# Attention: two masked blocks of exponentials are added before turning

## The edit

A query with place r in its tile uses of the tile before the keys at places over r, and of its own tile those at places up to r. The two masked blocks of exponentials of a tile therefore never overlap, and VectorE adds them into one block (`merge_group`). TensorE turns this one block where it turned two, 12 turns for a pair where there were 22. ScalarE copies the turned block of both heads as it is (`PTa`), and VectorE copies it multiplied by a mask of zeros and ones, which leaves the keys of the tile before (`PTm`). The sum over values is then the whole block times the values of the own tile, plus the masked block times the difference of the values, former tile less own tile. GpSimd forms that difference once for each pair (`step_values`), and the copy of the weighed sums out of PSUM (`take_x`) goes from VectorE to ScalarE. The declarations of the semaphores are left out below.

```diff
@@ -93,9 +93,10 @@
 STEPS = PAIRS * GROUPS
 FIRST_STEADY = 2 * GROUPS - 1
-KEYS_OF = (((0, 0, 2),), ((1, 1, 2), (2, 2, 1)), ((2, 3, 1), (3, 3, 2), (4, 4, 2), (5, 5, 1)))
 A_TURN, A_SUM = 4, 6
 A_BLOCKS = 2 * T - 1
+STRICT = T - 1
+SUMMED_TILES = ((0, 1), (2,), (3, 4, 5))
 
 BLOCK_OF = [(t, j) for t in range(T) for j in range(t + 1)]
@@ -141,7 +142,7 @@
         sb("keep_w_in", [P, KT * FF - DUOS * S - KT * DM])
         with ExitStack() as st:
-            PTa = sb("PTa", [P, 2, A_BLOCKS * P], F32, st)
+            PTa, PTm = sb("PTa", [P, 2, T, P], F32, st), sb("PTm", [P, 2, STRICT, P], F32, st)
             woT = sb("w_oT_raw", [P, KT, EK * P], F32, st)
         with ExitStack() as st:
@@ -181,7 +182,9 @@
             NMa, RSa = [sb(n, [P, 2, 2, T], F32, st) for n in ("NMa", "RSa")]
             RIa = sb("RIa", [P, 2, T], F32, st)
-            sb("spare", [P, 1444], F32, st)
+            dva = [sb(f"dva{s}", [P, 2, STRICT, D], F32, st) for s in range(2)]
+            prev = sb("prev", [P, P], F32, st)
+            sb("spare", [P, 1444 - 4 * STRICT * D - P], F32, st)
             qd = [sb(f"qd{s}", [P, S], F32, st) for s in range(2)]
             sb("spare_x", [P, 32], F32, st)
...
@@ -364,6 +367,7 @@
             nc.gpsimd.memset(win[:, :], 0.0)
             nc.gpsimd.memset(sinks[:, :], 0.0).then_inc(s_["sinks_zeroed"], 1)
+            nc.gpsimd.memset(prev[:, :], 1.0)
             step(nc.gpsimd.memset(causal[:, :], 0.0))
             nc.gpsimd.affine_select(out=ident[:, :], in_=ident[:, :], compare_op=ALU.not_equal, fill=1.0, base=0,
@@ -380,6 +384,17 @@
             nc.gpsimd.affine_select(out=win1[:, P:BLK], in_=win1[:, P:BLK], compare_op=ALU.is_ge, fill=MASKED, base=0,
                                     pattern=[[-1, SINK]], channel_multiplier=1).then_inc(s_["consts"], 1)
+            nc.gpsimd.affine_select(out=prev[:, :], in_=prev[:, :], compare_op=ALU.is_gt, fill=0.0, base=0,
+                                    pattern=[[-1, P]], channel_multiplier=1).then_inc(s_["prev_ready"], 1)
+
+            def step_values(p):
+
+                s = p % 2
+                pool.wait_ge(v_in[s], 32 * (p // 2 + 1))
+                if p >= 2:
+                    pool.wait_ge(s_["weighed"], GROUPS * (p - 1))
+                nc.gpsimd.tensor_tensor(dva[s][:, :, :, :], va[s][:, :, 0:STRICT, :], va[s][:, :, 1:T, :], ALU.subtract)\
+                    .then_inc(s_["values_stepped"], 1)
 
             def split_strip(i):
@@ -425,11 +440,18 @@
             for kt in range(KT):
                 nc.gpsimd.tensor_scalar(w_inH[:, kt, 0:HF], w_inS[:, kt, 0:HF], 1.0, 0.0, ALU.mult, ALU.add).then_inc(s_["w_in_high"], 1)
+            gather_sinks(0)
+            step_values(0)
             for p in range(PAIRS):
-                gather_sinks(p)
+                if p:
+                    if p + 1 < PAIRS:
+                        step_values(p + 1)
+                    gather_sinks(p)
                 if 1 <= p <= KT:
                     split_x(p - 1)
                 split_strip(p)
+                if p == 0:
+                    step_values(1)
                 scale_x(p)
 
@@ -509,11 +531,24 @@
 
                 p, g = divmod(i, GROUPS)
-                act.wait_ge(s_["turned"], 2 * i + 1)
                 if p:
-                    act.wait_ge(s_["weighed"], GROUPS * (p - 1) + min(g + 1, GROUPS - 1) + 1)
-                blk, a = max(4 * g - 1, 0), P if g == 0 else 0
-                nc.scalar.activation(PTa[:, 0, blk * P:(4 * g + 3) * P], banks[:, A_TURN, a:], ACT.Copy).then_inc(s_["turned_in_act"], 1)
+                    act.wait_ge(s_["weighed"], GROUPS * (p - 1) + (1, 3, 3)[g])
+                for h in range(2):
+                    act.wait_ge(s_["turned"], 2 * i + h + 1)
+                    if h:
+                        act.wait_ge(s_["strict"], i + 1)
+                    nc.scalar.activation(PTa[:, h, 2 * g:2 * g + 2, :].rearrange("p t q -> p (t q)"), banks[:, A_TURN + h, 0:2 * P], ACT.Copy)\
+                        .then_inc(s_["turned_in_act" if h else "plain"], 1)
+
+            def take_x(p):
+
+                act.wait_ge(s_["weighed"], GROUPS * (p + 1))
+                if 2 <= p < KT + 2:
+                    act.wait_ge(s_["x_low"], p - 1)
+                elif p >= 2:
+                    act.wait_ge(s_["x_scaled"], p - 1)
+                nc.scalar.activation(xU[p % 2][:, :].rearrange("p (h n) -> p h n", h=2), banks[:, A_SUM:A_SUM + 2, 0:HALF], ACT.Copy)\
+                    .then_inc(s_["x_taken"], 1)
 
             def fused_high(i):
@@ -542,6 +577,7 @@
             fused_high(3)
             copy_group(3)
+            take_x(0)
             copy_group(4)
             for i in range(FIRST_STEADY, STEPS):
@@ -549,6 +585,8 @@
                 if i + 1 < STEPS:
                     exp_tile(i + 1, 1)
+                if i % GROUPS == 0:
+                    take_x(i // GROUPS - 1)
             def wait(name, n):
                 if n > 0:
@@ -773,14 +811,31 @@
                                                    accum_out=NMa[:, s, h, t:t + 1]).then_inc(s_["masked"], 1)
 
+            def merge_group(i):
+
+                p, g = divmod(i, GROUPS)
+                u = 1 if g == 0 else 0
+                dve.wait_ge(s_["expd"], 2 * T * p + 4 * g + 4)
+                both = Pa[p % 2][:, :, 2 * g + u:2 * g + 2, :]
+                nc.vector.tensor_tensor(both[:, :, :, BLK:WIN], both[:, :, :, BLK:WIN], both[:, :, :, 0:P], ALU.add)\
+                    .then_inc(s_["merged"], 1)
+
             def copy_group(i):
 
                 p, g = divmod(i, GROUPS)
-                dve.wait_ge(s_["turned"], 2 * i + 2)
+                u = 1 if g == 0 else 0
                 if p:
-                    dve.wait_ge(s_["weighed"], GROUPS * (p - 1) + min(g + 1, GROUPS - 1) + 1)
-                blk, a = max(4 * g - 1, 0), P if g == 0 else 0
-                nc.vector.tensor_copy(PTa[:, 1, blk * P:(4 * g + 3) * P], banks[:, A_TURN + 1, a:]).then_inc(s_["turned_in_dve"], 1)
+                    dve.wait_ge(s_["weighed"], GROUPS * (p - 1) + (1, 3, 3)[g])
+                if i == 0:
+                    dve.wait_ge(s_["prev_ready"], 1)
+                t = 2 * g - 1 + u
+                for h in (1, 0):
+                    dve.wait_ge(s_["turned"], 2 * i + 2)
+                    if h == 0:
+                        dve.wait_ge(s_["plain"], i + 1)
+                    nc.vector.tensor_tensor(PTm[:, h, t:2 * g + 1, :], banks[:, A_TURN + h, u * P:2 * P].rearrange("p (k q) -> p k q", q=P),
+                                            prev[:, :].unsqueeze(1).broadcast_to((P, 2 - u, P)), ALU.mult)\
+                        .then_inc(s_["strict" if h else "turned_in_dve"], 1)
 
             def copy_sinks(p):
@@ -841,10 +896,13 @@
             mask_group(0)
             mask_group(1)
+            merge_group(0)
             copy_group(0)
             mask_group(2)
+            merge_group(1)
             low_of_w_o()
             copy_group(1)
+            merge_group(2)
             low_of_w_in(0)
             mask_group(3)
@@ -856,11 +914,13 @@
             mask_group(5)
             fused_low(2)
+            merge_group(3)
             fused_low(3)
             copy_sinks(0)
             copy_group(3)
-            take_x(0)
+            merge_group(4)
             copy_group(4)
+            merge_group(5)
             for i in range(FIRST_STEADY, STEPS):
                 p, g = divmod(i, GROUPS)
@@ -875,8 +935,8 @@
                 if last:
                     copy_sinks(p)
-                if g == 0:
-                    take_x(p - 1)
+                if i + 1 < STEPS:
+                    merge_group(i + 1)
             def wait(name, n):
                 if n > 0:
@@ -1184,14 +1244,13 @@
 
                 p, g = divmod(i, GROUPS)
+                pe.wait_ge(s_["expd"], 2 * T * p + 4 * g + 4)
+                pe.wait_ge(s_["merged"], i + 1)
                 for h in range(2):
-                    pe.wait_ge(s_["expd"], 2 * T * p + 4 * g + 3 + h)
-                    wait("turned_in_dve" if h else "turned_in_act", i)
-                    for j in range(4):
-                        t, own = 2 * g + j // 2, j % 2
-                        if t == 0 and not own:
-                            continue
-                        last = nc.tensor.transpose(banks[:, A_TURN + h, j * P:(j + 1) * P], Pa[p % 2][:, h, t, own * BLK:own * BLK + P], ident[:, :])
+                    wait("turned_in_act", i)
+                    wait("turned_in_dve", i)
+                    for u in range(2):
+                        last = nc.tensor.transpose(banks[:, A_TURN + h, u * P:(u + 1) * P], Pa[p % 2][:, h, 2 * g + u, BLK:WIN], ident[:, :])
                     last.then_inc(s_["turned"], 1)
 
@@ -1216,12 +1275,16 @@
                 if g == GROUPS - 1:
                     pe.wait_ge(s_["sinks_in"], p + 1)
-                for key, t, n in KEYS_OF[g]:
-                    for h in range(2):
-                        at, blk = t % G3 * P, t + key
```

(15 more changed lines are left out.)

## The program it belongs to

```python
def _attn_ref(q, k, v, n_sink, window):          # n_sink 4, window 128
    scores = scale * np.matmul(q, k.transpose(0, 1, 3, 2))
    pos = np.arange(S)
    is_sink = pos[None, :] < int(n_sink)
    rel = pos[:, None] - pos[None, :]
    in_window = (rel >= 0) & (rel < int(window))
    keep = is_sink | in_window
    scores = np.where(keep, scores, -1000000000.0)
    scores = scores - np.max(scores, axis=-1, keepdims=True)
    a = np.exp(scores)
    a = a / (np.sum(a, axis=-1, keepdims=True) + 1e-09)
    return np.matmul(a, v)

def reference(**kwargs):
    attn_out = _attn_ref(**attn_kwargs)
    x = attn_out.transpose(0, 2, 1, 3).reshape(B, S, H * D)
    x = _moe_ref(x=x, **moe_kwargs)
    return _moe2_ref(x=x, **moe2_kwargs)
```

## Baseline

| What | Before |
| --- | --- |
| time, median of 3 runs | 365.9 us (365.77 to 367.11) |
| time of the profiled execution | 366.61 us |
| span of the profiled execution | 364.6 us |
| granted TensorE clock, mean | 1.000 |
| TensorE matmuls busy | 349.8 us (96%) |
| VectorE busy | 187.5 us (51%) |
| ScalarE busy | 161.5 us (44%) |
| GpSimd busy | 105.9 us (29%) |

### Profiler output for the unedited kernel

One profiled execution on the slowest core, in us unless ns is written; L12 is line 12 of the kernel. 1 busy time (PEld: TensorE's weight loads), 2 busy tenths in 40 slices (PEclk: granted clock), 3 DMA queues, 4 the chain that ended last, 5 costly groups with the idle time before them and its releaser, 6 DMA issues.

```text
span 364.6 us, 6780 instructions
## 1 busy us (share of the span) xinstructions
PE 349.8 (96%) x2510; PEld 285.0 (78%) x2510; DVE 187.5 (51%) x556; ACT 161.5 (44%) x448; POOL 105.9 (29%) x124
## 2 busy tenths in 40 slices
PE   8998999999899999999999998799999999999996
PEld 3665666666597887778878877689998889999884
DVE  3983777777614376365356574976569200255100
ACT  4871577777614556355435555551125213111111
POOL 5420777644406015501001377573004000000000
PEclk9999999999999999999999999999999999999999
DMA  8742565564231100000000034210000120000021
GB/s 265 265 153 63 184 213 186 193 210 121 65 103 32 29 2 2 1 2 0 3 2 0 7 114 130 56 34 26 2 0 0 59 82 33 2 0 2 34 81 58
DMA packets 13664, 25.62 MB, mean 70 GB/s; under 512 B 1633, under 2 KB 5825, under 8 KB 13633
## 3 DMA queue, kind: packets, MB, share of 16 engines
q1 hardware_dynamic: 13632, 25.20, 21.2%
HBM read 22.00 MB, written 3.19 MB: 69 GB/s over the span
## 4 chain that ended last, share of the span: by engine, by line
PE 83%; DVE 5%; POOL 4%; DMA 2%; ACT 2%; issue 2%; DVEq 0%; POOLq 0%
PE banks L1373 14%; PE banks L1158 11%; PE banks L1160 11%; PE banks L1159 11%; PE banks L1222 6%; PE banks L1180 6%; PE banks L1194 5%; PE banks L1262 5%; PE banks L1278 4%; PE banks L1306 3%; PE banks L1328 2%; DMA raw<-in_w_sgT 2%; PE banks L1230 2%; POOL w_sgL L444 2%; PE banks L1392 1%
## 5 line engine op out<-in xcount | busy, mean ns | idle before, releaser
L506 ACT ACTIVATE Pa<-Pa,NMa 128x260 f32<-128x260 f32 (+1 forms) x96 | 46.3, 484 | 24.0 <-DVE NMa L772 23.9
L574 ACT ACTIVATE Pb<-Pb,NM 128x128 f32<-128x128 f32 (+5 forms) x48 | 31.7, 661 | 23.5 <-DVE NM L909 23.5
L772 DVE CUSTOM_DVE_ANT_0 Pa<-banks,win 128x260 f32<-128x260 f32 (+1 forms) x96 | 33.7, 401 | 9.9 <-PE banks L1180 9.8
L1020 DVE SCALAR_TENSOR_TENSOR G<-banks,g_col,b_row 128x384 f32<-128x384 f32 x16 | 9.9, 618 | 51.1 <-PE banks L1373 51.1
L909 DVE CUSTOM_DVE_ANT_0 Pb<-banks,causal 128x128 f32<-128x128 f32 (+5 forms) x48 | 27.7, 621 | 14.8 <-PE banks L1262 14.8
L1373 PE MATMUL banks<-w_sgL,vnH 128*128 128x384 f32 x96 | 32.4, 338 | 0.0
L623 ACT ACTIVATE gH<-G 128x384 fp32r<-128x384 f32 x16 | 8.4, 526 | 43.6 <-DVE G L1023 43.6
L1180 PE MATMUL banks<-kd,qd 64*128 64x260 f32 (+1 forms) x192 | 27.0, 403 | 0.3 <-DMA qd<-in_qT 0.3
L1194 PEld LDWEIGHTS banks<-ident,Pa 128*128 128x128 f32 x176 | 18.8, 141 | 9.9 <-ACT Pa L506 4.9
L1194 PE MATMUL banks<-ident,Pa 128*128 128x128 f32 x176 | 24.7, 281 | 1.4 <-ACT Pa L506 0.8
L1278 PE MATMUL banks<-ident,Pb 128*128 128x128 f32 x168 | 23.4, 276 | 1.1 <-ACT PTL L583 1.0
(11 more groups left out here) (156 smaller groups left out, 847.7 us busy)
## 6 DMA issues: line engine op xcount, KB each, us to landing
kd<-in_kT SPq DMA_DIRECT2D x8, 396.0 KB, 4.3
qd<-in_qT SPq DMA_DIRECT2D x8, 384.0 KB, 5.4
va<-in_v SPq DMA_DIRECT2D x8, 384.0 KB, 3.3
R<-inverses SPq DMA_DIRECT2D x16, 192.0 KB, 3.3
out<-O SPq DMA_DIRECT2D x12, 256.0 KB, 2.0
raw<-in_w_sgT SPq DMA_DIRECT2D x9, 256.0 KB, 2.7
w_in_raw<-in_w_in SPq DMA_DIRECT2D x2, 1024.0 KB, 9.5
raw<-in_w_b SPq DMA_DIRECT2D x8, 193.0 KB, 3.4
```

The lines of the kernel that those rows point to most:

```text
L506: nc.scalar.activation(Pa[s][:, h, t, a:WIN], Pa[s][:, h, t, a:WIN], ACT.Exp, bias=NMa[:, s, h, t:t + 1], scale=-1.0, accum_out=RSa[:, s, ...
L574: nc.scalar.activation(Pb[e][t][:, :], Pb[e][t][:, :], ACT.Exp, bias=NM[:, e, t:t + 1], scale=-1.0, accum_out=RS[:, 2 * duo + e, t:t + 1]) ...
L772: nc.vector.tensor_tensor_reduce(out=Pa[s][:, h, t, a:WIN], in0=banks[:, 2 * u + h, 0:WIN - a], in1=m[:, :], scale=-SCALE, scalar=3.0e38, ...
```

## Measured

Run time went up by 7.5%.

The changed kernel takes 393.9 us (median of 4 runs, 393.16 to 395.59) against 366.5 us for the kernel before on the same chip. The ratio is 1.0752, with a 95% interval of 1.0706 to 1.0799: 27.4 us slower. The time lies above the range of the forecast. All times here are medians of fast runs: one of the four runs of the kernel without the addition, and one of the ten of the kernel that also lacks the subtraction and the masked copies, came out over 1.5% above the fastest of its kernel and is left out.

The account below looks back on a forecast made before the run. TensorE was taken to limit the attention stage before, a ring of waits after: 4.1 + 4.1 + 3.5 + 0.5 = 12.2 us a pair in place of 9.9, six pairs adding 14 us, making 380 us, range 371 to 390.

Parts of the forecast that it names:

- the addition's chain of waits: Attention stage: VectorE adds a group's blocks only after ScalarE's four exponentials, and masks the next group only after that; 4.1 us.
- TensorE is the limit before and saves 10 turns a pair: Attention stage: TensorE busy throughout, 9.89 us a pair; 10 of 22 turns go, 0.14 us each, leaving about 8.5 us.
- The ring of waits: Attention stage, per group: addition 0.75, first mask 0.42, exponentials 2.0, two half copies 0.36 each, handovers 0.2; 4.1 us, nothing overlapping.
- the whole ring: Steady loop of the attention stage: a pair takes 12.2 us in place of 9.9, adding 6 x 2.3 = 14 us.
- GpSimd's subtraction costs nothing: Attention stage: not stated in the prediction; its sum simply has no term for GpSimd's subtraction of the values.
- The start and the end of the stage I leave equal.: Attention stage outside the steady loop: no change in time assumed, nor in the rest of the kernel.
- Six pairs in the steady loop.: Attention stage: six pairs run in the steady loop, each 2.3 us longer, adding 14 us.
- TensorE's idle time is free: Attention stage: TensorE stops being the limit and its savings turn into idle time; no cost was given for that.
- The strongest way to the other side: Attention stage: exponentials run ahead, hiding the ring; TensorE stays the limit, 80 turns of 0.14 us gained, 357 us; faster 0.07.

## Looking back

### Why the prediction was wrong

The direction was right and the size was off by half: 380 us was forecast with a range to 390, and 393.9 was measured. The main cause of the outcome is that the change put new work of VectorE and GpSimd into a chain through all engines, in a stage where TensorE had been the limit. With the addition and the subtraction both left out, 22.8 of the 27.4 us were gone; with the masked copies left out too, all of it. The forecast had priced the addition's chain of waits but had no term for GpSimd's subtraction, which alone is worth 10.0 us.

- **TensorE is the limit before and saves 10 turns a pair.** This held. The saving is 1.13 us for a pair at full clock, where 1.4 was read from the mean. None of it reached the time.
- **The ring of waits: addition, first mask, four exponentials, two copies, and the next addition only behind them.** This mechanism held, and so did its price. The forecast had 4.1 us for a step, and the trace has 3.92 us from one addition to the next where no operation of GpSimd ran beside the addition. The forecast had 12.2 us for a pair, and with GpSimd's subtraction left out the pairs in the middle took 11.79 to 12.53 us (11.69 us as the mean of all seven intervals). Taking the wait alone out of the changed kernel gave 7.8 us, and taking the addition out 11.7 us, where the forecast had 14 us for the whole ring.
- **GpSimd's subtraction costs nothing.** The forecast did not say so, but its sum has no term for it: this step failed. With the subtraction left out, the kernel took 383.9 us, 10.0 us less. GpSimd was not the limit and is not now (busy 31% of the span). It costs through what stands beside it and behind it. Four additions in the pairs ran beside it and took 1.70 to 1.84 us in place of 0.69, some 4 us together. But it needs no addition to cost time: with the addition left out altogether, the subtraction still cost 11.0 us (382.2 us with it, 371.2 us without). It then costs by a later start of the pairs, by 3.7 us, and by GpSimd's own list, where the gathering of the sinks stands behind the subtraction, and the subtraction behind the arrival of the values. TensorE waited 3.23 us for the gathered sinks in the second pair of the changed kernel, and 7.0 us in four pairs of the kernel without the addition; with the subtraction gone as well, no turn of the sinks waited for them.
- **"The start and the end of the stage I leave equal."** The end was equal, the start was not: the first turn of the sinks came at 36.52 us in place of 30.56, 6.0 us later. There, too, the subtraction has the largest part: left out, the turn came 3.4 us earlier. The low parts of the right half of the weight `w_in` took VectorE 3.05 us before and 4.26 us after, with GpSimd's subtraction of 1.99 us in the same stretch, and 2.49 us with the subtraction left out. TensorE's products of the two weights waited behind them. The masked copies are worth another 2.2 us there.
- **"Six pairs in the steady loop."** The seven intervals between the pairs' turns of the sinks grew, each by 3.27 us on average, not six by 2.3. That is 22.9 us in place of 14.
- **TensorE's idle time is free.** The forecast said that savings turn into idle time, and left it at that. The idle time also lowered the granted clock, to 0.78 in one stretch of 10 us, just where the chain passes through TensorE behind a late addition: score products of 2.04 us in place of 1.15. With turns added that nobody reads, the clock stayed full and the time fell by 5.9 us. This overlaps with the other terms, as the clock came back to 0.995 by itself once addition and subtraction were left out.
- **The strongest way to the other side**, exponentials that run ahead and a time of 357 us, did not happen. Between 50 and 120 us VectorE stood idle 14.9 us for exponentials ahead of its additions. Even with addition, subtraction and masked copies all gone, the kernel took 365.5 us and not 357.

The prices as the runs give them, against 393.9 us: addition 11.7 us, of which its wait is at least 7.8; subtraction 10.0 us; masked copies 5 to 6 us once those two are gone. Each holds what the clock gave back with it, and how much that is was not separated. How the subtraction's 10.0 us divide in the changed kernel between the later start, the slowed additions and the late sinks was not separated either.

### What to carry to other kernels

Where one engine is full and the others are idle for a quarter of the time, work moved to the others is free only if no engine's list now waits on a later stage of the same step. Add up the ring from an operation to its next turn, and compare it with the full engine's time for that step. Then check each new operation of GpSimd against what VectorE does beside it, and against what stands behind it in GpSimd's own list: its price shows up in VectorE's durations and in engines that wait for GpSimd's next results, not in its own busy time. An operation that waits for a transfer holds up all that stands behind it. Where TensorE will fall idle, price its instructions on the chain at the lower clock as well.

### What the runs showed of the hardware

- An addition of VectorE over 128x512 elements in SBUF took 0.69 us alone and up to 1.84 us beside GpSimd's subtraction of 1.53 us. VectorE's masks of 260 columns, which read one input from PSUM, kept their mean of 0.42 us in all kernels.
- Even a VectorE operation on 12 columns was caught: the one on the sums had a median of 0.71 us in the changed kernel and of 0.72 with GpSimd's subtraction left out (longest 1.51), against 0.17 before. One of them ended at 86.79 us, 0.02 us after an operation of GpSimd of 0.83 us that had started before it. So other operations of GpSimd than the subtraction catch it too; in the kernel before, two of the eight fell beside GpSimd's product of 1.82 us and took 1.08 and 0.45 us.
- Sixteen more turns in each steady pair made the kernel 5.9 us faster, while the mean granted clock went from 0.955 to 0.990.
- Splitting products of 256 columns into two of 128 did not cost more: 24 instructions of 128 columns took 1.53 us where 16, half of them of 256 columns, took 1.52.
